# The low parts of the attention keys of jobs 1 to 3, computed by VectorE instead of GpSimd

## What was changed

The six subtractions that make the low parts of the keys of jobs 1, 2 and 3 (two per job, one for each head) leave GpSimd's instruction order and enter VectorE's. The first stands at `START - 4` and the second at `START - 3`. Job 0 had them on VectorE already; jobs 4 to 15 keep them on GpSimd.

```diff
-            done = {"chunks": 0, "parts": 0, "keys": 2}
+            done = {"chunks": 0, "parts": 0, "keys": 2 * FIRST}
@@ GpSimd: split_low and split_chunk
-                if done["keys"] > 2:
+                if done["keys"] > 2 * FIRST:
                     pool.wait_ge(s_kl, done["keys"])
@@ GpSimd: the main loop
-                    if place in PREP[7]:
+                    if place in PREP[7] and late(PREP[7][place]):
                         keys_low(PREP[7][place], 0)
                         keys_low(PREP[7][place], 1)
@@ VectorE
-            def first_keys_low(h):
-
-                dve.wait_ge(s_kh, h + 1)
-                nc.vector.tensor_tensor(k_both[D:P, h, :], raw(0)[1][D:P, h, :], k_both[D:P, h, :].bitcast(F32),
+            def first_keys_low(n, h):
+
+                dve.wait_ge(s_kh, 2 * n + h + 1)
+                nc.vector.tensor_tensor(k_both[D:P, h, :], raw(n)[1][D:P, h, :], k_both[D:P, h, :].bitcast(F32),
                                         ALU.subtract).then_inc(s_kl, 1)
@@ VectorE: the main loop
                 for h in range(2):
                     if place in PREP[5 + h]:
                         queries_low(PREP[5 + h][place], h)
+                for h in range(2):
+                    if place - h in PREP[7] and not late(PREP[7][place - h]):
+                        first_keys_low(PREP[7][place - h], h)
```

More of the change, by code:

```diff
@@ L1652, in _ @@
             queries_low(0, 1)
-            first_keys_low(0)
+            first_keys_low(0, 0)
             for place in range(-STEP, STEP * (NCHUNK - 1)):
@@ L1668, in _ @@
                     if n == 0 and u == 0:
-                        first_keys_low(1)
+                        first_keys_low(0, 1)
                 if place in INVERT:
```

## The computation

```python
def _attn_ref(q, k, v):                      # 4 x 8 heads, 576 positions, head size 64
    scores = scale * np.matmul(q, k.transpose(0, 1, 3, 2))
    scores = np.where(block_i >= block_j, scores, -1000000000.0)     # blocks of 64
    scores = scores - np.max(scores, axis=-1, keepdims=True)
    attn = np.exp(scores)
    attn = attn / (np.sum(attn, axis=-1, keepdims=True) + 1e-09)
    return np.matmul(attn, v)

def _moe_ref(x, w_in, w_out):                # 2304 tokens, 512 -> 2048 -> 512
    h = x @ w_in
    return (h * (1.0 / (1.0 + np.exp(-h)))) @ w_out

def _moe2_ref(x, w_in, w_out):
    h = x @ w_in
    return (h * (1.0 / (1.0 + np.exp(-1.702 * h)))) @ w_out

# reference(): _moe2_ref(_moe_ref(attention output, heads joined))
```

## Baseline

| what | value |
|---|---|
| measured time, median of 3 | 916.05 us |
| the profiled execution's own time | 917.23 us |
| span in the profile | 915.4 us |
| TensorE busy | 901.5 us (98%) |
| VectorE busy | 575.8 us (63%) |
| ScalarE busy | 428.4 us (47%) |
| GpSimd busy | 510.3 us (56%) |
| VectorE busy from 20 to 40, 40 to 60 and 60 to 80 us | 16.56, 15.16, 14.57 us of 20 |
| GpSimd busy in the same stretches | 17.97, 18.26, 18.20 us of 20 |
| TensorE busy in the same stretches | 18.07, 19.84, 19.23 us of 20 |
| one low part of keys on GpSimd (L787), median of 26 | 1430 ns |

### One profiled run, no edit

The page is one execution under the profiler, slowest core; times in us unless marked ns, Lnnn a source line. Parts: engine busy times, 40 slices in busy tenths (PEclk is TensorE's granted clock), DMA queues, the critical chain, the costliest instruction groups (busy, mean ns, idle before and its releaser), DMA issues.

```text
span 915.4 us, 15176 instructions
## 1 busy us (share of the span) xinstructions
PE 901.5 (98%) x5288; PEld 795.2 (87%) x5288; DVE 575.8 (63%) x1107; ACT 428.4 (47%) x908; POOL 510.3 (56%) x616
## 2 busy tenths in 40 slices
PE   7999999999999999999999999899999999999998
PEld 7888877787778777877788889899999999999997
DVE  6876756676667666666535524567766577755665
ACT  5777634453445344534323323446544456444442
POOL 6999438666676677668855600346632467313242
PEclk9999999999999999999999999999999999999999
DMA  9844698767689865997538915987777977789744
GB/s 268 232 140 111 187 328 277 243 213 263 204 290 339 266 195 179 318 315 263 210 133 301 327 67 152 359 262 243 261 260 240 318 262 256 238 256 331 243 160 151
DMA packets 82924, 221.08 MB, mean 242 GB/s; under 512 B 7712, under 2 KB 9760, under 8 KB 76960
## 3 DMA queue, kind: packets, MB, share of 16 engines
q1 hardware_dynamic: 82416, 219.38, 72.9%
q10 hardware_dynamic: 432, 0.72, 0.2%
HBM read 165.68 MB, written 50.86 MB: 237 GB/s over the span
## 4 chain that ended last, share of the span: by engine, by line
PE 88%; POOL 1%; DMA 1%; DVE 1%; ACT 0%; issue 0%; POOLq 0%; SPq 0%; ACTq 0%
PE ps_y L1119 20%; PE ps_y L1178 18%; PE ps_h L1102 7%; PE ps_h L1104 6%; PE ps_h L1103 6%; PE ps_a L1149 5%; PE ps_a L1152 5%; PE ps_a L1151 5%; PE ps_a L1081 4%; PE ps_a L1069 4%; PE ps_a L1051 1%; PE ps_a L1049 1%; DMA w_form<-f_split 1%; PE ps_h L1152 1%; PE ps_h L1151 1%; PE ps_h L1149 1%
## 5 line engine op out<-in xcount | busy, mean ns | idle before, releaser
L1119 PE MATMUL ps_y<-g_hi,w_hl 128*128 128x512 f32 (+1 forms) x640 | 188.8, 378 | 0.0
L1178 PE MATMUL ps_y<-b_hi,w_out 128*128 128x384 f32 x672 | 170.9, 335 | 1.5 <-DVE b_lo L1617 1.0
L1119 PEld LDWEIGHTS ps_y<-g_hi,w_hl 128*128 128x128 f32 x640 | 111.9, 189 | 16.2
L1178 PEld LDWEIGHTS ps_y<-b_hi,w_out 128*128 128x128 f32 x672 | 121.3, 188 | 2.4 <-issue 1.3
L1301 ACT ACTIVATE g_f<-ps_h 128x512 f32<-128x512 f32 (+1 forms) x71 | 40.8, 574 | 175.7 <-PE ps_h L1104 175.5
L1119 PE MATMUL ps_y<-g_lo,w_hl 128*128 128x512 f32 (+1 forms) x320 | 118.3, 370 | 0.0
L1178 PE MATMUL ps_y<-b_lo,w_out 128*128 128x384 f32 x336 | 112.3, 334 | 0.0
L1562 DVE SCALAR_TENSOR_TENSOR g_f<-g_f,ps_h 128x512 f32<-128x512 f32 x63 | 43.3, 687 | 108.6 <-ACT g_f L1301 107.8
L1102 PE MATMUL ps_h<-x_hi,w_hl 128*128 128x512 f32 (+1 forms) x284 | 111.5, 393 | 0.0
L1104 PE MATMUL ps_h<-x_lo,w_hl 128*128 128x512 f32 (+1 forms) x284 | 107.6, 379 | 0.0
L1103 PE MATMUL ps_h<-x_hi,w_hl 128*128 128x512 f32 (+1 forms) x284 | 107.2, 378 | 0.0
(11 more groups left out here) (169 smaller groups left out, 1949.3 us busy)
## 6 DMA issues: line engine op xcount, KB each, us to landing
w_form<-f_split SPq DMA_DIRECT2D x168, 256.0 KB, 4.3
w_out<-o_split SPq DMA_DIRECT2D x42, 1024.0 KB, 6.2
w_hl<-w_split SPq DMA_DIRECT2D x30, 1024.0 KB, 7.5
w_split<-w_hl SPq DMA_DIRECT2D x16, 1024.0 KB, 7.7
w_raw<-w_chunks SPq DMA_DIRECT2D x30, 512.0 KB, 5.6
f_split<-stage SPq DMA_DIRECT2D x24, 512.0 KB, 4.3
o_split<-stage SPq DMA_DIRECT2D x24, 512.0 KB, 4.4
k_raw<-kT SPq DMA_DIRECT2D x28, 288.0 KB, 6.5
```

The costliest lines, as they stand in the source:

```text
L1119: last = nc.tensor.matmul(bank_y(t, k), lhs, rhs, start=(part == 0 and f == 0 and (t > 0 or k % 2 == 0)), stop=(part == 2 and f == NF - 1) ...
L1178: last = nc.tensor.matmul(bank_b(f, b), lhs, rhs, start=AFRESH[f] and d == 0 and p == 0 and part == 0, stop=(d == 1 and p == 1 and part == ...
```

## Forecast, written ahead of the run

TensorE was taken to bound the kernel, busy 98% of the span. Delays of 1.7 + 1.2 + 1.8 us in jobs 1 to 3, less 0.8 us, gave 3.9 us, shaded a little to 919.6 us, range 917.0 to 921.3.

## Timing with the edit

The edit cost 0.86% of the run time.

The changed kernel took 923.97 us (median of four runs, 922.62 to 924.31), the kernel before 915.83 us (914.89 to 916.2). The ratio is 1.0086 with a 95% interval of 1.0073 to 1.01: 8.1 us slower.

The account below looks back on a forecast made before the run.

Parts of the forecast that it names:

- The prediction's way to the other side: VectorE reaches these places earlier, its idle time elsewhere hides the six subtractions, and only GpSimd's wait goes: 915.3 us.
- 1.7 and 1.8 us of delay: Jobs 1 and 3: TensorE starts the scores needing the queries' low parts 1.7 and 1.8 us late.
- 1.0 us each: Length taken for each of the six subtractions given to VectorE, two per job in jobs 1 to 3.
- the term for job 2: Scores of job 2: of 2.0 us added, 0.78 us idle before L1567 takes up a part, leaving 1.2 us.
- the credit of 0.8 us for freeing GpSimd: At 77.01 us TensorE's 0.77 us wait for a split weight chunk goes, as GpSimd is ahead: -0.8 us.
- The prediction's 4.7 us: Delays of the scores in jobs 1, 2 and 3 together: 1.7 + 1.2 + 1.8 us, before the 0.8 us credit.
- TensorE is busy without a break from 80 us on: TensorE is 100% busy from 80 us on, so time lost early is not given back later.
- Shading the sum: The 3.9 us sum is lowered a little, since engines delayed together find some other waits shortened; forecast 919.6 us.

## Looking back

### Why the time rose by twice what was predicted

**The main cause was foreseen.** The kernel became 8.1 us slower in the main because TensorE waits longer for the low parts of the queries. The six subtractions stand on VectorE right ahead of the low parts of the queries, and TensorE's first scores of each job stand right behind those. In a second pair of traces TensorE waited 5.6 us more between 30 and 100 us in the changed kernel, 4.8 of them for these low parts. With the same six operations moved by a few places on VectorE, the kernel took 917.15 us in place of 923.97: their place, not their number, makes 6.3 of the 8.1 us, beside a kernel before of 915.3 us in that run. The prediction's way to the other side, idle time of VectorE that hides the subtractions, exists only at those other places; there it hid most of their cost, although they took 1.0 to 1.2 us each.

**Jobs 1 and 3 were sized about rightly.** The prediction had 1.7 and 1.8 us of delay, 3.5 in all; with these two jobs alone moved, the kernel took 919.81 us against 915.86, 4.0 more. The two traces have waits for the low parts of the queries of 1.44 and 1.88 us in job 1 and 1.45 and 1.88 us in job 3, beside 0.2 to 0.6 us that transposes wait for a multiplication which now stands behind the first subtraction. A subtraction took 0.76 to 0.82 us in the first trace of the changed kernel, but in the second three of the four met GpSimd and took 1.2. Each also costs time beyond its own length: two subtractions of a single column, 0.16 us each, delayed what came after them by 0.73 us. That 1.0 us each came out about right is in part luck.

**The first step that failed is the term for job 2, 1.2 us.** It took job 0's 1.0 us per subtraction as a fixed price. That figure was itself a disturbed one: in the second traces the same two operations took 1.18 and 0.76 us. In job 2 the two met GpSimd's two-input subtractions of the weight chunks: 1.25 us each, GpSimd's four stretched from 3.2 to 3.96 us, and TensorE waited 0.39 + 1.79 = 2.2 us, 2.0 more than the 0.16 us it had waited already. In the second trace the pair took 1.97 us and the wait was 1.34, 1.0 us more than in the second trace of the kernel before. With job 2 alone moved, the kernel took 918.78 us against 915.61, 3.2 us more where the term was 1.2; the lower clock, in five of its seven executions, accounts for about 1.6 of them beyond what the kernel before has. With an operation of the same size but one input in SBUF, VectorE took 0.75 us, GpSimd 3.18 us, and the kernel 919.69 us. The Trainium skill, in "SBUF — State Buffer", section "SBUF: two separate sides", says that a VectorE operation with two SBUF inputs and a GpSimd operation that reads SBUF exclude each other for a whole instruction; the traces agree, with 0.76 against 1.25 us for one shape.

**The second, and by size the largest, is a term that was missing: the clock.** The prediction had nothing for it. TensorE's clock fell to its lower level in all five executions of the changed kernel whose clock is known (mean 0.998 in four and 0.996 in one). In the traced one it fell to a mean of 0.57 between 62 and 66 us, right after the two waits of job 2, and 20 matmuls took 4.50 us in place of 2.81. Over the five this lengthens TensorE's work by 2.2 us on average, by 1 minus the clock, times the span. The kernel before has it too, but in 15 of 54 executions, 0.5 us on average. So the net is 1.7 us. That is an account of time at the lower clock, and not what the program would win back: the 15 executions of the kernel before with a fall were only 0.3 to 1.0 us longer than the others, by the mean on each of three chips, and in the second trace of the changed kernel, where the fall came after job 1, the wait in job 2 was 1.34 us where the first trace, with its fall behind job 2, has 2.2. With ten small matmuls in each of the waits the clock stayed at 1.00 in four executions of four, and with the one-input operation as well; both were taken on a chip on which the kernel before rarely had a fall, so that the waits bring the falls is likely and not proven. The Trainium skill, in "TensorE: Matmul & The Clock Gate", section "What's actually happening", says that idleness of TensorE lowers its clock; the traces agree, with the two falls of the changed kernel right behind waits of 1.79 and 1.88 us.

**The third is the credit of 0.8 us for freeing GpSimd.** It was read off one wait at 77 us in one trace, whose execution had taken 917.23 us where the median is 915.8. A second trace of the kernel before, 915.0 us by its own time, has no such wait. With the low parts of the keys of jobs 1 to 3 left out on every engine, the kernel took 915.11 us against 915.61, a ratio of 0.9998 (0.9989 to 1.0008): no gain shows. A small one is not ruled out: with job 3's two subtractions alone moved into VectorE's idle times the kernel took 915.01 us against 915.86, a ratio of 0.9991 (0.9982 to 1.0).

**The sum.** 5.6 us of waits and 1.7 us of clock make 7.3 of 8.1 us; the interval of the ratio runs from 6.7 to 9.2 us, so the remaining 0.8 us is within what is uncertain. The prediction's 4.7 us less 0.8 us of credit gave 3.9 us, shaded to 919.6 us. The direction and the main mechanism held, and the waits alone come near its 4.7 us; what it lacked is the clock, and what it should not have counted on is the credit. It also said that TensorE is busy without a break from 80 us on. It is not, with 2.0 us idle between 400 and 600 us in the second trace of the kernel before, but in the changed kernel that stretch has 2.0 and 2.3 us, so nothing was given back there, as forecast. Shading the sum "a little, since engines that are delayed together find some of their other waits shortened" had no base in a row, and the range of 917.0 to 921.3 us had no room for a price that the clock adds.

What stays open is which of the executions have one fall and which two. How much contention alone costs was not timed apart either: 923.97 less 919.69 us, with and without the second input, is contention and clock together, 4.3 us, of which the clock makes up to 2.2 by the executions' clocks.

### What to carry to other kernels

Price an operation that moves to a busy in-order engine by what stands right behind it, not by the engine's share: the same six operations cost 8.1 us ahead of a result that TensorE waits for and 1.8 us a few places earlier. Take its duration as a range (0.76 to 1.25 us here) when an engine that was seen to disturb it is active at that place, and add a term for TensorE's clock when a change makes new waits. A gain that rests on a single wait of a single trace should be looked for in a second trace first.

### What the runs showed of the hardware

- A VectorE subtraction of 64x576 float32 with both inputs in SBUF took 0.76 us undisturbed and up to 1.25 us beside GpSimd; GpSimd's four subtractions of 128x256 took 3.2 us undisturbed and up to 4.24 us beside VectorE. With an operation that has one input in SBUF neither was disturbed (0.75 and 3.18 us, in job 2).
- Two VectorE operations of one single column (64x1), set between operations that begin at partition 0, put off what followed by 0.73 us, though each lasted 0.16 us. The Trainium skill has a rule that fits, in "VectorE: DVE Perf Modes", section "Two Vector instructions with no wait between them": an instruction whose operands begin in another quadrant than those before it starts only when all earlier ones have finished. No run here separates the change of partitions from the semaphore wait ahead of the operation.
- In the traces of the changed kernel the granted clock of TensorE fell right behind waits of 0.39 and 1.79 us in one and of 1.88 us in the other, while other waits of 1.34 to 1.88 us in the same traces brought no fall. The mean clock was below 1.00 in all five executions of the changed kernel, in five of seven with job 2 alone moved, in one of four with jobs 1 and 3 moved, in 15 of 54 of the kernel before, and in none of four where the waits were filled with ten matmuls. One fall made 20 matmuls 1.7 us longer.
